# Attention chunks with matmuls grouped by tile shape, alternating row halves, and w1 loaded in 8 KB rows

## The edit

The loops over batches are replaced by one unrolled sequence over all 24 chunks (g). In it:

- In the scores the products of the two row halves alternate, and write banks 0 and 1 in every chunk instead of three banks in turn.
- A step runs the scores of the next chunk, then the 128 x 128 work (state with queries, transpose, logits sum), then the work on column halves (values with probabilities, state sum), then the logits parts.
- The transposed maximum, the row of maxima and the slot inputs of a batch move to chunks 2, 3 and 3 of the next one; they have a bank of their own for the result, and x has two more slots. Two operations on the maxima use all 128 rows instead of 32.
- w1 comes in 16 transfers of 1 MB, spread over chunks 3 to 23.

```diff
-                for j in range(2) if half is None else (half,):
-                    if needed(12 * b + 2 * c + j - 2):
-                        pe.wait_ge(probs_ready, 12 * b + 2 * c + j - 2)
-                    for p in range(PAIRS):
-                        last = pe.matmul(heads((2 * c + j) % 3)[:, p, :], kT[64 * j:64 * j + 64, p, :],
+                if g > 0:
+                    pe.wait_ge(probs_ready, 2 * g)
+                for p in range(PAIRS):
+                    for j in range(2):
+                        last = pe.matmul(heads(j)[:, p, :], kT[64 * j:64 * j + 64, p, :],
                                          qT[64 * j:64 * j + 64, p, :], start=True, stop=True)
-                    last.then_inc(scores_ready, 1)
+                        if p == PAIRS - 1:
+                            last.then_inc(scores_ready, 1)
...
+            def y_from_state(g):
+                b, c = divmod(g, CH)
+                pe.wait_ge(xT_stored, g)
+                pe.wait_ge(state_stored, 10 * b + 2 * c)
+                pe.wait_ge(qd_ready, 5 * b + c)
+                for p in range(PAIRS):
+                    pe.matmul(ps_y[:, p, :], state[:, p, :], qd[:, g % 2, p, :], start=(p == 0), stop=False,
+                              skip_group_check=True)
...
+            def step(g):
+                b, c = divmod(g, CH)
+                last = g == TILES - 1
+                if not last:
+                    scores(g + 1)
+                if b > 0 and c == 2:
+                    max_transpose(b - 1)
+                if b > 0 and c == 3:
+                    max_row(b - 1)
+                if b > 0 and c == 4:
+                    x_transpose(g - 2)
+                if c > 0:
+                    y_from_state(g)
+                if g == 1:
...
+                if g > 0 and not (b > 0 and c == 3):
+                    x_transpose(g - 1)
+                if g > 1:
+                    logits_sum(g - 2)
+                if last:
+                    logits_parts(g - 1)
+                y_from_chunk(g)
+                if c < CH - 1:
+                    state_sum(g)
+                if b > 0 and c == 3:
                     slot_inputs(b - 1)
...
+                if g > 0 and not last:
+                    logits_parts(g - 1)
...
-            def load_w1(e, k):
-                sp.dma_start(w1a[:, e, k], w1[e][:, k]).then_inc(w1_in, 16)
+            def load_w1(i):
+                e, k = i // 2, 2 * (i % 2)
+                sp.dma_start(w1a[:, e, k:k + 2], w1[e][:, k:k + 2]).then_inc(w1_in, 16)
...
+                if g > 2:
+                    for i in range((g - 3) * 16 // 21, (g - 2) * 16 // 21):
+                        load_w1(i)
```

More of the change, by code:

```diff
@@ L66, in build @@
         SLOT = 16384
-        MISC = base + 8 * SLOT + CH * D * 4
+        XS = CH + 2
+        MISC = base + 8 * SLOT + XS * D * 4
         def at(name, shape, off, dt=F32):
@@ L76, in sem @@
             return ctx.enter_context(nc.semaphore(name))
-        x = slot("x", 8, [CH, D])
+        x = slot("x", 8, [XS, D])
         ring = at("ring", [3, QKV], MISC)
@@ L92, in build @@
         cn = at("cn", [TILES, SLOTS], MISC + 49152)
-        hs = at("hs", [2, 512], MISC + 64256)
-        slinT = at("slinT", [KT, SLOTS], MISC + 68352)
+        hs = at("hs", [2, 512], base + 8 * SLOT + 12288)
+        slinT = at("slinT", [KT, SLOTS], MISC + 64256)
         cst = slot("cst", 0, [TILES, P])
@@ L227, in build, with unit @@
         block = ctx.enter_context(nc.Block())
-        def unit(c):
-            r = ring[:, c % 3, :]
+        def unit(g):
+            r = ring[:, g % 3, :]
             qT = r[:, 0:512].rearrange("p (h t) -> p h t", h=PAIRS)
@@ L237, in _ @@
         def _(sp):
-            W1_WITH = ((0,), (1, 2), (3,), (4,), (5, 6), (7,))
-            def load_w1(e, k):
-                sp.dma_start(w1a[:, e, k], w1[e][:, k]).then_inc(w1_in, 16)
[L245 to L297, removed]
+            def load_w1(i):
+                e, k = i // 2, 2 * (i % 2)
+                sp.dma_start(w1a[:, e, k:k + 2], w1[e][:, k:k + 2]).then_inc(w1_in, 16)
+            def load_qk(g):
+                if g > 2:
+                    b, c = divmod(g - 3, CH)
+                    if c == 0:
+                        sp.wait_ge(scores_ready, 2 * (g - 3) + 2)
+                    else:
+                        sp.wait_ge(qd_ready, 5 * b + c)
+                sp.dma_start(ring[:, g % 3, 0:1024], qkv[g][:, 0:1024]).then_inc(qk_in[g % 3], 16)
@@ new lines, in load_kv @@
+            def load_kv(g):
+                if g > 2:
+                    b, c = divmod(g - 3, CH)
+                    if c < CH - 1:
+                        sp.wait_ge(statesum_done, 5 * b + c + 1)
+                    else:
+                        sp.wait_ge(yT_done, g - 2)
+                k = 1024 if g % CH < CH - 1 else 1536
+                sp.dma_start(ring[:, g % 3, k:QKV], qkv[g][:, k:QKV]).then_inc(kv_in[g % 3], 16)
+            load_qk(0)
+            load_kv(0)
+            load_qk(1)
@@ L301, in load_w2 @@
+            for g in range(1, TILES):
+                if g + 1 < TILES:
+                    load_qk(g + 1)
+                load_kv(g)
+                if g == 1:
+                    sp.dma_start(qtab[:], qtab_d).then_inc(qtab_in, 16)
+                    sp.dma_start(phis[:], phi).then_inc(phi_in, 16)
+                if g > 2:
+                    for i in range((g - 3) * 16 // 21, (g - 2) * 16 // 21):
+                        load_w1(i)
             def load_w2(e, n):
@@ L364, in _, with scale_keys, scale_queries @@
             pool.wait_ge(small_in, 16)
[L366 to L387, removed]
+            def scale_keys(g):
+                b, c = divmod(g, CH)
+                k = unit(g)[2]
+                pool.wait_ge(kv_in[g % 3], 16 * (g // 3) + 16)
+                if 5 * b + c - 1 > 0:
+                    pool.wait_ge(statesum_done, 5 * b + c - 1)
+                nc.gpsimd.tensor_tensor(
+                    kd[:, (5 * b + c) % 2, :].rearrange("p (h d) -> p h d", h=H), k.rearrange("p (h d) -> p h d", h=H),
+                    ktab[:, c, :].unsqueeze(2).broadcast_to([P, H, DH]), ALU.mult).then_inc(kd_ready, 1)
+            def scale_queries(g):
+                qT = unit(g)[0]
+                pool.wait_ge(scores_ready, 2 * g + 2)
+                if g > 1:
+                    pool.wait_ge(yT_done, g - 1)
+                nc.gpsimd.tensor_tensor(qd[:, g % 2], qT, qtab[:], ALU.mult).then_inc(qd_ready, 1)
+            for g in range(TILES):
+                if g == 1:
+                    pool.wait_ge(qtab_in, 16)
+                if g % CH > 0:
+                    scale_queries(g)
+                if g % CH < CH - 1:
+                    scale_keys(g)
             pool.wait_ge(slin_done, B)
@@ L407, in y_transposed, with scores @@
[L407 to L422, removed]
+            def scores(g):
+                qT, kT, _, _ = unit(g)
+                pe.wait_ge(qk_in[g % 3], 16 * (g // 3) + 16)
+                if g > 0:
[3 more added lines that the diff above has]
+                        last = pe.matmul(heads(j)[:, p, :], kT[64 * j:64 * j + 64, p, :],
+                                         qT[64 * j:64 * j + 64, p, :], start=True, stop=True)
+                        if p == PAIRS - 1:
+                            last.then_inc(scores_ready, 1)
@@ new lines, in y_from_state, with y_from_chunk @@
+            def y_from_state(g):
[6 more added lines that the diff above has]
+                              skip_group_check=True)
+            def y_from_chunk(g):
+                c = g % CH
+                v = unit(g)[3]
+                pe.wait_ge(kv_in[g % 3], 16 * (g // 3) + 16)
+                pe.wait_ge(probs_ready, 2 * g + 2)
+                if c == 0 and g > 0:
+                    pe.wait_ge(xT_stored, g)
@@ L426, in y_transposed, with state_sum @@
                         last = pe.matmul(ps_y[64 * j:64 * j + 64, p, :], v[:, 64 * h:64 * h + 64],
-                                         probs[:, c % 2, j, p, :], start=(c == 0 and p == 0), stop=(p == PAIRS - 1),
+                                         probs[:, g % 2, j, p, :], start=(c == 0 and p == 0), stop=(p == PAIRS - 1),
                                          skip_group_check=True)
                 last.then_inc(yT_done, 1)
-            def state_sum(b, c):
-                v = unit(c)[3]
+            def state_sum(g):
+                b, c = divmod(g, CH)
+                v = unit(g)[3]
                 pe.wait_ge(kd_ready, 5 * b + c + 1)
+                if c == 0 and b > 0:
+                    pe.wait_ge(state_stored, 10 * b)
                 for p in range(PAIRS):
@@ L438, in state_sum, with x_transpose, logits_parts, logits_sum @@
                         at_h = slice(P * p + 64 * j, P * p + 64 * j + 64)
-                        last = pe.matmul(ps_state[r, p, r], kd[:, c % 2, at_h], v[:, at_h],
+                        last = pe.matmul(ps_state[r, p, r], kd[:, (5 * b + c) % 2, at_h], v[:, at_h],
```

(209 more changed lines are left out.)

27 lines of the change are left out of this document (2 added, 25 removed).

## What the kernel has to compute

```python
B, H, S, D = 4, 8, 768, 64
for t in range(S):                                    # attention
    state = gamma * state + einsum('bhd,bhe->bhde', k[:, :, t], v[:, :, t])
    y[:, :, t] = scale * einsum('bhd,bhde->bhe', q[:, :, t], state)
x = y.transpose(0, 2, 1, 3).reshape(3072, 512)

logits = x @ phi                                      # phi: 512 x 32
d = exp(logits - logits.max(0)); d /= d.sum(0) + 1e-9
slot_input = d.T @ x                                  # 32 x 512, 4 slots for each of 8 experts
for e in range(8):                                    # w1: 8 x 512 x 1024, w2: 8 x 1024 x 512
    slot_out[e] = relu(slot_input[e] @ w1[e]) @ w2[e]
c = exp(logits - logits.max(1)); c /= c.sum(1) + 1e-9
x = c @ slot_out

h = x @ w_in                                          # 512 x 2048
out = (h * sigmoid(1.702 * h)) @ w_out                # 2048 x 512
```

## Where the time went without the edit

| | before |
|---|---|
| time, median of three runs | 484.54 us (484.42 to 487.06) |
| span of the profiled execution | 483.6 us |
| TensorE busy | 473.5 us, 98% of the span |
| VectorE / ScalarE / GpSimd busy | 228.4 / 182.3 / 49.4 us |
| chain that ended last | TensorE 93%, VectorE 3%, issue 1%, DMA 1%, ScalarE 1% |
| scores, line L403 (384 instructions) | 44.3 us busy, mean 292 ns |
| probabilities times values, L426 (384) | 27.1 us busy, mean 285 ns |
| state times queries, L421 (160) | 22.9 us busy, mean 286 ns |
| chunk loads (ring) | 44 of 512 KB and 4 of 256 KB |
| w1 loads | 32 of 512 KB, median 7.7 us from issue to landing |
| granted TensorE clock | 2.4 GHz throughout |

### Its profile

One profiled execution on the slowest core, in us unless ns is written; L12 is line 12 of the kernel. 1 busy time (PEld: TensorE's weight loads), 2 busy tenths in 40 slices (PEclk: granted clock), 3 DMA queues, 4 the chain that ended last, 5 costly groups with the idle time before them and its releaser, 6 DMA issues.

```text
span 483.6 us, 8770 instructions
## 1 busy us (share of the span) xinstructions
PE 473.5 (98%) x3358; PEld 375.5 (78%) x3358; DVE 228.4 (47%) x399; ACT 182.3 (38%) x342; POOL 49.4 (10%) x52
## 2 busy tenths in 40 slices
PE   7999999999999999999999999999999999999997
PEld 7888788788886334777888888888888888888885
DVE  1443644636426303866654445444544544454442
ACT  1132222222331206665544444444444544444442
POOL 2432423324311000000000000000000000000000
PEclk9999999999999999999999999999999999999999
DMA  8799989889898998500020002000200020001002
GB/s 298 242 382 411 333 258 356 284 284 336 260 382 322 401 425 356 248 0 2 0 87 1 1 0 87 0 0 0 87 0 0 2 85 0 0 27 61 0 0 87
DMA packets 19752, 73.80 MB, mean 153 GB/s; under 512 B 2192, under 2 KB 2448, under 8 KB 17296
## 3 DMA queue, kind: packets, MB, share of 16 engines
q1 hardware_dynamic: 19440, 72.69, 41.1%
q10 hardware_dynamic: 288, 0.77, 0.5%
HBM read 67.16 MB, written 6.29 MB: 152 GB/s over the span
## 4 chain that ended last, share of the span: by engine, by line
PE 93%; DVE 3%; issue 1%; DMA 1%; ACT 1%; POOL 0%; DVEq 0%; POOLq 0%; ACTq 0%
PE bank L677 54%; PE bank L403 8%; PE bank L426 5%; PE bank L653 5%; PE bank L421 4%; PE bank L583 3%; PE bank L613 3%; PE bank L448 3%; PE bank L439 2%; PE bank L458 2%; DMA ring<-in_qkv_dram 1%; PE bank L471 1%; PE bank L548 1%; PE bank L645 1%; PE bank L466 1%
## 5 line engine op out<-in xcount | busy, mean ns | idle before, releaser
L677 PE MATMUL bank<-whi,ghi 128*128 128x512 f32 x384 | 151.0, 394 | 0.0
L677 PE MATMUL bank<-wlo,ghi 128*128 128x512 f32 x384 | 149.0, 389 | 0.0
L677 PE MATMUL bank<-whi,glo 128*128 128x512 f32 x384 | 149.0, 389 | 0.0
L1016 DVE TENSOR_TENSOR gf<-bank,sg 128x512 f32<-128x512 f32 x96 | 66.3, 691 | 67.6 <-ACT sg L814 67.3
L1023 DVE TENSOR_TENSOR glo<-gf,ghi 128x512 fp32r<-128x512 f32 x96 | 66.5, 693 | 65.3 <-ACT ghi L722 65.3
L814 ACT ACTIVATE sg<-bank 128x512 f32<-128x512 f32 x96 | 57.4, 597 | 80.4 <-PE bank L653 80.4
L677 PEld LDWEIGHTS bank<-whi,ghi 128*128 128x128 f32 x384 | 72.1, 188 | 18.7 <-issue 2.4
L722 ACT ACTIVATE ghi<-gf 128x512 fp32r<-128x512 f32 x96 | 60.7, 633 | 66.8 <-DVE gf L1016 66.8
L677 PEld LDWEIGHTS bank<-wlo,ghi 128*128 128x128 f32 x384 | 72.1, 188 | 15.2 <-issue 0.5
L677 PEld LDWEIGHTS bank<-whi,glo 128*128 128x128 f32 x384 | 72.1, 188 | 15.1
L860 DVE TENSOR_TENSOR probs<-bank,dmask 128x512 f32<-128x512 f32 x48 | 31.3, 686 | 37.1 <-PE bank L403 36.8
(11 more groups left out here) (99 smaller groups left out, 310.5 us busy)
## 6 DMA issues: line engine op xcount, KB each, us to landing
ring<-in_qkv_dram SPq DMA_DIRECT2D x44, 512.0 KB, 6.5
w1a<-in_w_dram SPq DMA_DIRECT2D x32, 512.0 KB, 7.7
w<-in_w_dram SPq DMA_DIRECT2D x11, 1024.0 KB, 8.7
out_dram<-ot SPq DMA_DIRECT2D x24, 256.0 KB, 2.1
w<-in_w_dram SPq DMA_DIRECT2D x10, 512.0 KB, 7.4
win<-in_w_in_dram SPq DMA_DIRECT2D x4, 1024.0 KB, 12.7
wraw<-in_w_out_dram SPq DMA_DIRECT2D x4, 1024.0 KB, 12.6
ring<-in_qkv_dram SPq DMA_DIRECT2D x4, 256.0 KB, 5.0
```

Of the source, the lines that this page charges most:

```text
L677: last = pe.matmul(bank[:, 4 + j, :], left[:, f % 4, P * j:P * j + P], right, start=(f == 0 and i == 0), stop=(f == FT2 - 1 and i == 2))
L1016: nc.vector.tensor_tensor(gf[:, f % 2, :], bank[:, f % 2, :], sg[:, f % 2, :], ALU.mult).then_inc(gf_ready, 1)
```

## On the chip

The changed kernel takes 464.30 us (463.88 to 464.59, four runs) against 484.48 us of the kernel before in the same series.

The account below looks back on a forecast made before the run. The prediction took TensorE to bound the attention: 484.5 - 12 (alternating scores) - 1 (tile shapes) - 3 (softmax) + 3 (waits for loads) = 471.5 us, range 464 to 480 us.

Parts of the forecast that it names:

- TensorE bounds the attention: Mid attention: TensorE is busy 39.75 of 40 us, while the sixteen DMA engines are 0.89 busy at 292 GB/s.
- the stages behind it only shift: After the attention: loads of w2 and everything that follows shift along; no gain or loss of their own was put on them.
- Alternating halves overlap: Scores of each chunk: alternating row halves take 1.02 to 1.3 us instead of 1.64, say 0.5 us in 24 chunks, 12 us.
- Fewer changes of tile shape: TensorE's work in each chunk: fewer changes of tile shape gain about 0.05 us a chunk, 1 us in all.
- Spreading the softmax: Batch ends: spreading the softmax over three chunks gives back about 1 us, three times, 3 us.
- one stretch of 4.54 us: A batch's end, from transposed maximum to slot inputs: 4.54 us pass, of which the chunk's listed work fills about 3.4.
- Loads near their limit: Loads of a chunk and its w1 share: 1.8 MB in 4.7 us needs about 385 GB/s; 3 us lost to ring waits.

## Review

### Why the prediction was right, and where its terms were off

The main cause is shown. In the scores, eight products of 128 columns for each chunk sit on the two halves of TensorE's rows. Alternating the halves cut them from 1.64 to 1.09 us a chunk, the same 1.09 us that four products over all rows take. With only the two loops of the scores swapped back in the changed kernel it took 477.67 instead of 464.30 us, 13.4 us more. By the rows 13.1 us are the scores; in the profiled execution, 13.7 us longer, another 0.6 us came from a clock that stayed at 1.2 GHz longer at the start.

The profiled spans differ by 21.2 us. Between the first product with the state and the end of the last chunk's product with the probabilities, 19.3 us are gone. TensorE's busy time there fell from 122.56 to 103.92 us, 18.6 less: 11.5 in the scores of the 21 chunks that lie in it (0.55 each), 1.6 in the scores of chunk 3, which had been split, and 5.5 in all other work, which runs nearly the same instructions in another order. Its idle time fell from 2.0 to 1.4 us. The remaining 1.8 us lie before that stretch; they hold shorter scores of the first chunks and a different stretch at the low clock, which no run separates.

Point by point, of 20.2 us measured where 13 were forecast:

- **TensorE bounds the attention, and the stages behind it only shift.** Right. From the end of the last chunk's product to the gated network it is 51.3 us before and after.
- **Alternating halves overlap; the kernel's own column halves showed it (1.02 us for eight products of the same width); 0.5 us a chunk, 12 us.** Right, about 1 us small: 0.55 us a chunk, 13.1 us. The Trainium skill's page "TensorEngine Tiling (Array Packing)", section "Key Properties", says that different tiles can load weights and multiply in parallel. This case's trace agrees, with 1.64 against 1.09 us, and adds that here the gain came only when the products of the two halves alternated in the program. Whether it is the weight loads or the products that overlap was not separated.
- **The split of chunk 3.** It was overlooked. In three batches the two halves of these scores ran apart, 1.08 us each. That is 2.16 - 1.64 = 0.52 us above the usual scores, three times, 1.6 us by the rows of the kernel before, which one undivided group gives back.
- **Fewer changes of tile shape, priced at 1 us in all.** Mis-sized most: all work other than the scores fell by 5.5 us. With only the transpose moved back behind the state sum the kernel took 466.92 us, 2.6 more, of which 2.1 are the transpose's place by the rows. It costs 0.58 us there and 0.44 us behind work of its own tile shape. The rest of the 5.5 us is read from rows and not run alone; among it are products with the state that now stand behind work of their own shape (0.89 instead of 1.09 us) and logits sums (0.14 instead of 0.34 us). The same page and section of the Trainium skill says that changing the tiling mode drains TensorE; the trace agrees in so far as a group that follows another shape takes 0.15 to 0.2 us longer.
- **Spreading the softmax, 3 us.** Mis-sized the other way. TensorE was idle for 0.6, 1.0 and 0.25 us at the three batch starts of the kernel before, 1.8 us in all, and is not idle there now; but around the last chunk it waits 1.1 us more, so that 0.65 us are left. The forecast read about 1 us of waiting in each of the three from one stretch of 4.54 us, and that batch was the one with 0.25. With the chain packed back into one chunk the kernel took 466.27 us, 2.0 more (1.6 by the spans).
- **Loads near their limit, 3 us given back in waits on the ring.** This step failed. The DMA engines are 1.00 busy at 386 to 400 GB/s, as foreseen, yet from 12 us to the last chunk TensorE waits for no load. Its waits for chunks did grow, from 0.6 to 2.7 us, but all of them lie in the first 12 us, before the steady part that the forecast was about: the scores of the second chunk now stand ahead of the first chunk's product with the probabilities, and its load lands only at 9.7 us. Nor did the 8 KB rows of w1 keep mid attention free of waits: with 4 KB rows the kernel took 464.47 us, at 398 GB/s. The busy share of 0.89 at 292 GB/s looked like a queue near its limit, and was not.

The forecast was thus right in its direction and main cause, and 7.2 us too high. That it stayed inside its range of 464 to 480 us, 0.3 us from the lower end, is in part luck: the order of the work was worth 4.5 us more than forecast, the split of chunk 3 another 1.6 and the loads 3, while the softmax gave over 2 us less.

One part alone would have given less than its share. The kernel before with only the scores alternating took 476.58 against 483.61 us, 7.0 us less where 21 chunks times 0.55 are 11.5. TensorE then waited 1.7 us more for the scaled queries, 1.5 us more for the probabilities and 1.3 us for w2, and 1.3 us less for the rest; 1.3 us of the difference stay open.

### What to carry to other kernels

Where products use half of the rows, let the halves alternate product by product: the same instructions took 1.64 us in two blocks and 1.09 us in turn, and only the order changed. (The column halves of this kernel alternated all along, and were not tried in blocks.) Read an overlap from the group's start to the next group's start or from the total busy time, since the mean of one instruction (291 to 292 ns) was the same in both. Put groups of one tile shape side by side, but look at who must copy between them: with the transpose and the logits sum moved to a place right ahead of the next user of the sum's bank, TensorE waited 0.7 us in nearly every chunk, 0.60 of it for a copy of the transposed result that stood ahead of the logits' copy on ScalarE. Compare two kernels' starts by the time of one instruction too: the clock column showed 1.00 where the instructions took 418 instead of 272 ns.

### What the runs showed that was not expected

- A DMA share of 1.00 does not mean that anybody waits. 386 to 400 GB/s were carried for 70 us beside a TensorE that was busy without a break between 50 and 90 us. Whether a still shorter chunk would run into the loads was not tried.
- The size of a transfer and of its rows made no difference in a full queue: 32 transfers of w1 of 512 KB at 4 KB a row and 16 of 1 MB at 8 KB both ran beside 398 to 400 GB/s. The Trainium skill's page "DMA: Bandwidth & Descriptors", section "Bandwidth", measured 341 GB/s for a transfer of 1 MB and 425 GB/s for one of 16 MB, issued from GpSimd; in this case, with SyncE keeping several transfers in the queue, the queue's depth seems to stand in for the size, which is argued and not tested.
- The cost of following another tile shape shows in three groups alike: the transpose 0.59 against 0.44 us, the logits sum 0.34 against 0.14 us, the product with the state 1.09 against 0.89 us behind the transposed maximum or a transpose.
- The start of the kernel takes part in comparisons of attention: with the loops swapped back and with the transpose moved, the clock stayed low until after 15 us instead of about 13, which lengthened work that the edits don't touch by 0.6 and 0.9 us.
